# A three-stage kernel (windowed attention, then two MLPs): the attention work between the first MLP's products is gathered into 15 places a batch instead of 26

## The chip, the cores and the metric

The kernel runs on one core of a Trainium2 chip. The metric is the device time of one execution in microseconds (us); lower is better. The core has TensorE (PE: matrix products, written to the banks of PSUM), VectorE (DVE), ScalarE (ACT), GpSimd (POOL) and SyncE (SP, which here only issues transfers). Each engine works through its own list of instructions in order and waits on semaphores that other engines raise.

## What is computed

```python
for c in range(S // 32):                       # 4 batches, 8 heads, S = 768, D = 64
    q_c = q[:, :, 32*c : 32*c + 32]
    k_ctx, v_ctx = 16 keys to the left, the chunk, 8 to the right
    k_full = concat(mem_k, k_ctx);  v_full = concat(mem_v, v_ctx)
    a = softmax(q_c @ k_full.T / sqrt(D))
    out[:, :, 32*c : 32*c + 32] = a @ v_full
x = out as [3072, 512]
h = x @ w_in;  x = (h * clip(h + 3, 0, 6) / 6) @ w_out        # first MLP, 512 -> 2048 -> 512
h = x @ w_in2; x = max(0.01 * h, h) @ w_out2                  # second MLP
```

## The kernel before

**Products.** Each MLP half is a matrix product in a seven-product Strassen scheme. Every operand is split into a high and a low part, and a product is three matmuls for each half of the contraction: high by high, high by low, low by high. In the up phase (`up(m)`, m = 0 for the first MLP) a product is 6 matmuls of 128x384 (line 541). Time there is counted in slots: `for s in range(U_SLOTS)`, and all engines walk the same slots in their own lists. A block row J of the weights has its seven products (order `SEQ` = 1, 2, 6, 5, 7, 3, 4) at slots 7J, 7J+2, ..., 7J+12, so that two J overlap; from slot 7 on nearly every slot holds one product, and before it slots 1, 3 and 5 hold none. A batch takes 8 J, so 56 slots. ACT copies products out of PSUM (`snap1`, `snap2`, `snap5`) and bends them (`bend`), DVE adds (`sum_block`) and gates (`gate`), and later products wait for these sums.

**Attention.** A group is 64 queries with all heads; a batch has 12 groups (`GPS`). Batch 0's attention is done before the up phase. The attention of batch b+1 is done between the products of batch b, for b = 0, 1, 2. A group n goes through these steps:

- `scores(n)`, TensorE, line 478: 8 small products of queries and keys; waits for the keys' transfer and for `centred` of group n-1, since there is one bank for scores.
- `centre(n)`, DVE, one slot later: row maximum and subtraction (lines 833, 835); `exponentiate(n)`, ACT, two slots later (line 623); `normalise(n)`, DVE, three slots later (lines 841 to 849).
- `turn(n)`, TensorE, line 490: 4 transposes of the probabilities; waits for `probs_ready`.
- `turned(n)`, ACT, one slot after the turn: copies the turned probabilities out of PSUM to the single buffer `probs_T` (line 627).
- `mix(n)`, TensorE, line 501: 8 small products with the values; waits for `probs_T`. `evict_x(n)`, ACT, one slot later, takes the result (line 636).
- SP issues the load of group n+3's keys one slot after `scores(n)` and of its values one slot after `mix(n)`.

**What sets the places.** The table `STAGE_SLOT` gives the slot of each scores (S), turn (A) and mix (V) of a batch; `stages_at(s, lag, kinds)` asks it, and every engine uses it with its own lag. Before, S of groups 0 and 1 stand at slots 3 and 4, then A0, V0, A1, V1, ... follow at every 1.6 slots (6, 7, 9, 11, 12, 14, ... 41, 43), and S of group i+2 is done right behind V of group i. TensorE thus leaves its products 26 times a batch: 2 times for a group's scores alone, 12 times for a turn alone, 10 times for a mix with scores behind it, 2 times for a mix alone. Such a leave is called a visit here; it comes after the product of its slot.

Of the kernel before, what the change touches and what calls it, by code (L numbers as in the profile page):

```python
# [54 lines left out]
def product(s):  # L55

    for op in SEQ:
        if at(s, OFFSET[op]) is not None:
            return at(s, OFFSET[op]), op
    return None  # L60
# [21 lines left out]


GPS = 12
STAGES = [("S", 0), ("S", 1)]
for _i in range(GPS):
    STAGES += [("A", _i), ("V", _i)]
STAGE_SLOT = {st: 3 + (8 * n) // 5 for n, st in enumerate(STAGES)}
for _i in range(2, GPS):
    STAGE_SLOT["S", _i] = STAGE_SLOT["V", _i - 2]  # L90
ALONE = 2 + 4


def attention_mlp_mlp(nc, dims, qk_t, v_w, w_laid, x2_dram, g_dram, out):
    B, H, S, D, NMEM = dims
# [9 lines left out]
    with ExitStack() as ctx:  # L105
        def sem(name):
            return ctx.enter_context(nc.semaphore(name))
# [66 lines left out]
        mixed = sem("mixed")  # L174
# [60 lines left out]
        def group_slot(n):  # L235

            return n if n < 3 + ALONE else n % 3

        def group_round(n):
            return 1 if n < 3 + ALONE else (n - 9) // 3 + 2  # L240

        def qk_of(n):
            slot = group_slot(n)
            return qk[:, slot, :] if slot < 3 else first_qk[:, slot - 3, :]
# [5 lines left out]
        def probs_of(n):  # L250
            if n < GPS and n % 3 == 2:
                return probs_first[:]
            return probs[:, n % 3 if n < GPS else n % 2]

        def score_bank(n):
            return (SCORE_BANK, 4)[n % 2] if n < GPS else SCORE_BANK
# [56 lines left out]
        def stages_at(s, lag, kinds):  # L313

            found = []
            b, rest = divmod(s - lag, 7 * CH)
            if 0 <= b < NB - 1:
                for (kind, i), slot in STAGE_SLOT.items():
                    if slot == rest and kind in kinds:
                        found.append((kind, GPS * (b + 1) + i))  # L320
            return found
# [148 lines left out]
        def _(pe):  # L470
            def scores(n):
                pe.wait_ge(qk_loaded[group_slot(n)], 16 * group_round(n))
                if n >= 2:
                    pe.wait_ge(centred, n - 1 if n < GPS else n)
                src = qk_of(n)
                for h in range(H):
                    p, hh = divmod(h, 2)
                    last = nc.tensor.matmul(ps[hh * QT:(hh + 1) * QT, score_bank(n), p * KEYS:(p + 1) * KEYS],  # L478
                                            src[:, h * QT:(h + 1) * QT],
                                            src[:, H * QT + h * KEYS:H * QT + (h + 1) * KEYS], start=True, stop=True)  # L480
                last.then_inc(scored, 1)

            def turn(n):
                pe.wait_ge(probs_ready, n + 1)
                if n:
                    pe.wait_ge(probs_T_ready, n)
                else:
                    pe.wait_ge(ident_ready, 1)
                for p in range(PAIRS):
                    last = nc.tensor.transpose(ps[0:KEYS, TURN_BANK, p * P:(p + 1) * P], probs_of(n)[:, p, :], ident[:])  # L490
                last.then_inc(probs_turned, 1)

            def mix(n):
                pe.wait_ge(probs_T_ready, n + 1)
                pe.wait_ge(v_loaded[group_slot(n)], 16 * group_round(n))
                if n:
                    pe.wait_ge(x_done, n)
                for p in range(PAIRS):
                    for hh in range(2):
                        h = 2 * p + hh  # L500
                        last = nc.tensor.matmul(ps[hh * D:(hh + 1) * D, MIX_BANK, p * QT:(p + 1) * QT],  # L501
                                                v_of(n)[:, h * D:(h + 1) * D],
                                                probs_T[:, p, hh * QT:(hh + 1) * QT], start=True, stop=True)
                last.then_inc(mixed, 1)
# [41 lines left out]
            def up(m):  # L546
                for s in range(U_SLOTS):
                    if product(s):
                        u_product(m, *product(s))
                    if m == 0:  # L550
                        for kind, n in stages_at(s, 0, "SA"):
                            if kind == "A":
                                turn(n)
                            elif n % GPS < 2:
                                scores(n)
                        for _, n in stages_at(s, 0, "V"):
                            mix(n)
                            if n % GPS + 2 < GPS:
                                scores(n + 2)

            def d_waits(m, b, op):
                if op == 2:
# [51 lines left out]
            for m in range(2):  # L614
                up(m)
                for n in range(ND):
                    d_unit(m, n)

        @block.scalar
        def _(act):  # L620
# [3 lines left out]

            def turned(n):
                act.wait_ge(probs_turned, n + 1)
                nc.scalar.copy(probs_T[:].rearrange("p a b -> p (a b)"), ps[0:KEYS, TURN_BANK, :]).then_inc(  # L627
                    probs_T_ready, 1)

# [96 lines left out]
            def up(m):  # L726
                for s in range(U_SLOTS):
                    if m == 0:
                        for _, n in stages_at(s, 1, "A"):
                            turned(n)  # L730
# [77 lines left out]
            for n in range(GPS):  # L808
                turned(n)
                if n + 2 < GPS:  # L810
                    exponentiate(n + 2)
                evict_x(n)
                if n in (4, 8):
                    high_01(0, n // 8)
                    high_2(0, n // 8)
                if n in (6, 10):
                    high_S(0, n // 10)
# [299 lines left out]
```

## Time and profile before

| | us |
|---|---|
| median of 3 runs | 1107.72 (1105.01 to 1109.73) |
| the profiled execution, its own time | 1111.19 |
| its span, first to last instruction | 1109.4 |
| TensorE busy in it | 1066.8 (96%) |
| DVE, ACT, POOL busy | 856.0 (77%), 540.1 (49%), 114.5 (10%) |
| up phase of the first MLP begins; last mix | 59.0; 308.4 |

The rows below come from the one profiled execution, in microseconds from the span's start. Matmuls are pipelined: a row's duration is longer than the step from one start to the next, and the step is what a matmul costs in a row of them.

### The profile page before, as it was taken

How to read it: one execution, taken by the hardware profiler on the slowest of the kernel's cores; microseconds unless marked ns; L12 is line 12 of the kernel's file. 1: busy time of each engine (PE TensorE's matmuls, PEld its weight loads, DVE VectorE, ACT ScalarE, POOL GpSimd, SP SyncE). 2: the span in 40 equal slices, each digit the busy share in tenths (PEclk: the TensorE clock that was granted, in tenths of full speed). 3: DMA queues.
4: the chain of work that ended last, by engine and by line, in shares of the span. 5: the costliest groups of instructions: out<-in, count | busy, mean ns of one | idle time of the engine just before them, and what ended most of it. 6: DMA issues, size and time to landing. Idle time of an engine off the chain costs nothing.

```text
span 1109.4 us, 18731 instructions
## 1 busy us (share of the span) xinstructions
PE 1066.8 (96%) x7104; PEld 1036.2 (93%) x7104; DVE 856.0 (77%) x1307; ACT 540.1 (49%) x898; POOL 114.5 (10%) x134
## 2 busy tenths in 40 slices
PE   6889999999999899999999899999999899999998
PEld 5669989989999899999999899999999899999998
DVE  5789987787788995867777798575698976859593
ACT  2447765565567744444444454243355444444441
POOL 1122200000014410000000241000125100000000
PEclk9999999999999999999999899999999899999999
DMA  8436635535347736252522362434368352524301
GB/s 215 126 94 196 190 117 159 186 116 156 121 142 249 235 129 201 71 195 90 185 87 86 116 207 98 171 115 171 131 204 273 136 185 86 193 92 162 124 29 43
DMA packets 90632, 163.19 MB, mean 147 GB/s; under 512 B 8528, under 2 KB 74064, under 8 KB 90032
## 3 DMA queue, kind: packets, MB, share of 16 engines
q1 hardware_dynamic: 86512, 147.32, 40.7%
q10 hardware_dynamic: 4032, 14.68, 4.1%
q8 instruction: 57, 0.93, 0.4%
q14 instruction: 31, 0.25, 0.1%
HBM read 99.06 MB, written 62.91 MB: 146 GB/s over the span
## 4 chain that ended last, share of the span: by engine, by line
PE 84%; DVE 8%; DMA 3%; issue 2%; ACT 2%; POOL 0%; SPq 0%; ACTq 0%; DVEq 0%; POOLq 0%
PE ps L602 42%; PE ps L541 34%; PE ps L478 3%; PE ps L501 3%; PE ps L490 2%; DMA w_raw<-in_w_down 2%; DVE o_lo L885 2%; DVE s L922 1%; DVE g L929 1%; DMA first_qk<-in_qk_t 1%; DVE o_lo L891 1%; DVE w_lo L855 1%; DVE w_lo L866 0%; DVE x L881 0%; ACT w_hi L654 0%
## 5 line engine op out<-in xcount | busy, mean ns | idle before, releaser
L541 PE MATMUL ps<-o_hi,w_hi 128*128 128x384 f32 x896 | 313.4, 350 | 17.6 <-DVE s L922 8.0
L541 PE MATMUL ps<-o_hi,w_lo 128*128 128x384 f32 x896 | 304.4, 340 | 0.0
L541 PE MATMUL ps<-o_lo,w_hi 128*128 128x384 f32 x896 | 303.9, 339 | 0.0
L602 PE MATMUL ps<-o_hi,w_hi 128*128 128x384 f32 x896 | 300.8, 336 | 0.0
L602 PE MATMUL ps<-o_lo,w_hi 128*128 128x384 f32 x896 | 300.8, 336 | 0.0
L602 PE MATMUL ps<-o_hi,w_lo 128*128 128x384 f32 x896 | 300.6, 335 | 0.0
L891 DVE TENSOR_TENSOR o_lo<-G,o_hi 128x768 fp32r<-128x768 f32 x224 | 213.7, 965 | 108.9 <-ACT o_hi L686 108.7
L686 ACT CAST o_hi<-G 128x768 fp32r<-128x768 f32 x224 | 187.5, 838 | 220.6 <-PE ps L602 197.8
L541 PEld LDWEIGHTS ps<-o_hi,w_hi 128*128 128x128 f32 x896 | 171.1, 191 | 26.6 <-issue 11.2
L541 PEld LDWEIGHTS ps<-o_lo,w_hi 128*128 128x128 f32 x896 | 171.7, 192 | 0.0
L541 PEld LDWEIGHTS ps<-o_hi,w_lo 128*128 128x128 f32 x896 | 171.3, 191 | 0.0
L602 PEld LDWEIGHTS ps<-o_hi,w_hi 128*128 128x128 f32 x896 | 169.5, 189 | 0.0
L602 PEld LDWEIGHTS ps<-o_hi,w_lo 128*128 128x128 f32 x896 | 169.4, 189 | 0.0
L602 PEld LDWEIGHTS ps<-o_lo,w_hi 128*128 128x128 f32 x896 | 169.4, 189 | 0.0
L922 DVE TENSOR_TENSOR s<-s,ps 128x384 f32<-128x384 f32 x192 | 104.0, 550 | 70.8 <-PE ps L541 69.8
L460 POOL TENSOR_TENSOR w_sum<-w_raw 128x256 f32<-128x256 f32 x32 | 27.2, 849 | 749.5 <-DVE w_lo L860 384.2
L721 ACT ACTIVATE g<-s,half 128x384 f32<-128x384 f32 x96 | 57.9, 616 | 25.3 <-DVE s L922 25.0
L700 ACT COPY s<-ps 128x384 f32<-128x384 f32 x64 | 30.5, 477 | 70.4 <-PE ps L541 70.4
L627 ACT COPY probs_T<-ps 96x512 f32<-96x512 f32 x48 | 28.0, 583 | 52.6 <-PE ps L490 52.4
L929 DVE SCALAR_TENSOR_TENSOR g<-g,s 128x384 f32<-128x384 f32 x96 | 52.0, 557 | 1.5 <-ACT g L721 1.4
L940 DVE SCALAR_TENSOR_TENSOR g<-s 128x384 f32<-128x384 f32 x96 | 52.4, 578 | 0.0
L478 PE MATMUL ps<-qk 66*64 66x96 f32 x672 | 41.6, 274 | 10.6 <-DMA qk<-in_qk_t 9.4
(61 smaller groups left out, 1035.0 us busy)
## 6 DMA issues: line engine op xcount, KB each, us to landing
g_dram<-g SPq DMA_DIRECT2D x256, 192.0 KB, 2.1
G<-g_dram SPq DMA_DIRECT2D x128, 384.0 KB, 4.4
qk<-in_qk_t SPq DMA_DIRECT2D x42, 330.0 KB
w_raw<-in_w_down ACTq DMA_DIRECT2D x16, 512.0 KB, 5.1
v_win<-in_v_w SPq DMA_DIRECT2D x42, 192.0 KB, 4.2
w_raw<-in_w_up ACTq DMA_DIRECT2D x12, 512.0 KB, 3.7
x<-d SPq DMA_DIRECT2D x16, 384.0 KB, 2.3
x<-x SPq DMA_DIRECT2D x4, 1536.0 KB, 7.2
```

Of the source, the lines that this page charges most:

```text
L478: last = nc.tensor.matmul(ps[hh * QT:(hh + 1) * QT, score_bank(n), p * KEYS:(p + 1) * KEYS], src[:, h * QT:(h + 1) * QT], src[:, H * QT + ...
L501: last = nc.tensor.matmul(ps[hh * D:(hh + 1) * D, MIX_BANK, p * QT:(p + 1) * QT], v_of(n)[:, h * D:(h + 1) * D], probs_T[:, p, hh * QT:(hh ...
L541: last = nc.tensor.matmul(ps[:, u_bank(J, op), 0:TH], wt, ot, start=(n == 0 and op in (1, 2, 5)), stop=(n == 5), skip_group_check=True)
L602: last = nc.tensor.matmul(ps[:, banks.start + e, 0:TH], wt, ot, start=(fresh and c == 0 and i == 0), stop=(c == CH - 1 and i == 2), skip_g ...
L627: nc.scalar.copy(probs_T[:].rearrange("p a b -> p (a b)"), ps[0:KEYS, TURN_BANK, :]).then_inc(probs_T_ready, 1)
L686: nc.scalar.copy(o_hi[:, n % RING], g_block(b, ROLE[op], u)).then_inc(o_hi_ready, 1)
L700: nc.scalar.copy(s2[J % 2][:], ps[:, J % 3, 0:TH]).then_inc(snapped2, 1)
L721: nc.scalar.activation(g[:, n % 4, :], U_H[blk](J), ACT.Relu, bias=half[:], scale=1.0 / 6.0).then_inc(bent, 1)
L891: nc.vector.tensor_tensor(o_lo[:, n % RING], g_block(b, ROLE[op], u), o_hi[:, n % RING].bitcast(F32), ALU.subtract).then_inc(o_ready, 1)
L922: nc.vector.tensor_tensor(s, s, ps[:, bank, 0:TH], ALU.add).then_inc(summed[blk], 1)
L929: nc.vector.scalar_tensor_tensor(out=tile, in0=tile, scalar=1.0, in1=h, op0=ALU.min, op1=ALU.mult).then_inc(gated, 1)
L940: nc.vector.scalar_tensor_tensor(out=tile, in0=h, scalar=0.01, in1=h, op0=ALU.mult, op1=ALU.max).then_inc(gated, 1)
```

## The change

The table of slots is replaced by 15 visits a batch, at slots `3 + (20*j)//7` (3, 5, 8, 11, 14, 17, 20, 23, 25, 28, 31, 34, 37, 40, 43). Visit j does the turn of group j-2, then the mix of group j-3, then the scores of group j, as far as these groups exist in the batch. The mix of a group now stands behind the turn of the next one, while `probs_T` is one buffer; so ACT's copy of a turn into `probs_T` also waits until the mix of the group before has read it.

```diff
-STAGES = [("S", 0), ("S", 1)]
-for _i in range(GPS):
-    STAGES += [("A", _i), ("V", _i)]
-STAGE_SLOT = {st: 3 + (8 * n) // 5 for n, st in enumerate(STAGES)}
-for _i in range(2, GPS):
-    STAGE_SLOT["S", _i] = STAGE_SLOT["V", _i - 2]
+def visit(j):
+
+    return 3 + (20 * j) // 7
+
+
+STAGE_SLOT = {(kind, i): visit(i + ahead) for i in range(GPS) for kind, ahead in (("S", 0), ("A", 2), ("V", 3))}
...
                     if m == 0:
-                        for kind, n in stages_at(s, 0, "SA"):
-                            if kind == "A":
-                                turn(n)
-                            elif n % GPS < 2:
-                                scores(n)
+                        for _, n in stages_at(s, 0, "A"):
+                            turn(n)
                         for _, n in stages_at(s, 0, "V"):
                             mix(n)
-                            if n % GPS + 2 < GPS:
-                                scores(n + 2)
+                        for _, n in stages_at(s, 0, "S"):
+                            scores(n)
...
             def turned(n):
                 act.wait_ge(probs_turned, n + 1)
+                if n:
+                    act.wait_ge(mixed, n)
                 nc.scalar.copy(probs_T[:].rearrange("p a b -> p (a b)"), ps[0:KEYS, TURN_BANK, :]).then_inc(
```

**TensorE's list, in the middle of a batch.** Before, a turn (line 490) and the mix with scores (501, 478) have a product of six matmuls (or two products) between them:

```order
L541 MATMUL ps<-o_hi,w_lo 128x384
L490 MATMUL ps<-ident,probs 96x128 x4
L541 MATMUL ps<-o_hi,w_hi 128x384
L541 MATMUL ps<-o_lo,w_hi 128x384
L541 MATMUL ps<-o_hi,w_lo 128x384
L541 MATMUL ps<-o_hi,w_hi 128x384
L541 MATMUL ps<-o_lo,w_hi 128x384
L541 MATMUL ps<-o_hi,w_lo 128x384
L501 MATMUL ps<-probs_T,v_win 64x64 x8
L478 MATMUL ps<-qk 64x96 x8
L541 MATMUL ps<-o_hi,w_hi 128x384
```

In the changed kernel the three stand together, with two or three products up to the next such place:

```order
L541 MATMUL ps<-o_lo,w_hi 128x384
L541 MATMUL ps<-o_hi,w_lo 128x384
L490 MATMUL ps<-ident,probs 96x128 x4
L501 MATMUL ps<-probs_T,v_win 64x64 x8
L478 MATMUL ps<-qk 64x96 x8
L541 MATMUL ps<-o_hi,w_hi 128x384
L541 MATMUL ps<-o_lo,w_hi 128x384
```

The turn has moved down to the mix of the group before.

**DVE's list, at the start of the second batch's attention** (its groups 0 and 1; lines 833/835 are `centre`, 841 to 849 `normalise`, 885 the low part of an operand, 929 a gate). Before, the two centres stand one gate apart, and the low part and a gate come between them and the first normalise:

```order
L833 TENSOR_REDUCE row_max<-ps 128x4
L835 TENSOR_TENSOR probs<-ps,row_max 128x384
L929 SCALAR_TENSOR_TENSOR g<-g,s_69 128x384
L833 TENSOR_REDUCE row_max<-ps 128x4
L835 TENSOR_TENSOR probs<-ps,row_max 128x384
L885 TENSOR_TENSOR o_lo<-x,o_hi 128x768
L929 SCALAR_TENSOR_TENSOR g<-g,s_1_71 128x384
L841 TENSOR_REDUCE row_sum<-probs 128x4
L843 TENSOR_SCALAR row_sum<-row_sum 128x4
L847 RECIPROCAL row_inv<-row_sum 128x4
L849 TENSOR_TENSOR probs<-probs,row_inv 128x384
```

In the changed kernel (its line numbers in this part are one lower) the second centre stands right ahead of the first normalise:

```order
L832 TENSOR_REDUCE row_max<-ps 128x4
L834 TENSOR_TENSOR probs<-ps,row_max 128x384
L928 SCALAR_TENSOR_TENSOR g<-g,s_69 128x384
L884 TENSOR_TENSOR o_lo<-x,o_hi 128x768
L928 SCALAR_TENSOR_TENSOR g<-g,s_1_71 128x384
L832 TENSOR_REDUCE row_max<-ps 128x4
L834 TENSOR_TENSOR probs<-ps,row_max 128x384
L840 TENSOR_REDUCE row_sum<-probs 128x4
L842 TENSOR_SCALAR row_sum<-row_sum 128x4
L846 RECIPROCAL row_inv<-row_sum 128x4
L848 TENSOR_TENSOR probs<-probs,row_inv 128x384
```

The second centre has moved behind the low part and the gate; on TensorE the turn that waits for this normalise now has five products behind group 0's scores, where it had three.

## Rows read from the trace of the kernel before

**Rows 1.** The page: share of the span on the chain that ended last, by engine.

```profile
PE 84%; DVE 8%; DMA 3%; issue 2%; ACT 2%; POOL 0%; SPq 0%; ACTq 0%; DVEq 0%; POOLq 0%
```

**Rows 2.** Waits of TensorE, 60 to 320 us: us in total, times, longest.

```profile
PE ps L490 <- DVE probs L849: 5.5, 3, 2.0
PE ps L478 <- DVE probs L835: 1.2, 2, 0.6
PE ps L501 <- ACT probs_T L627: 0.5, 1, 0.5
```

**Rows 3.** Timeline of TensorE, first batch start: start, us, line, operation, [idle before].

```profile
68.73 0.69 PE L541 MATMUL ps<-o_hi,w_hi 128*128 128x384 f32 x1
...
72.98 1.09 PE L490 MATMUL ps<-ident,probs 128*96 128x128 f32 x4 [1.96 <-DVE probs L849]
...
78.25 0.69 PE L541 MATMUL ps<-o_hi,w_hi 128*128 128x384 f32 x1
...
81.94 0.52 PE L541 MATMUL ps<-o_hi,w_lo 128*128 128x384 f32 x1
...
84.74 0.34 PE L541 MATMUL ps<-o_hi,w_lo 128*128 128x384 f32 x1
```

**Rows 4.** Timeline of TensorE, turn visit, then mix-and-scores visit, mid-batch.

```profile
104.10 0.34 PE L541 MATMUL ps<-o_hi,w_lo 128*128 128x384 f32 x1
104.28 0.60 PE L490 MATMUL ps<-ident,probs 128*96 128x128 f32 x4
...
105.61 0.34 PE L541 MATMUL ps<-o_hi,w_lo 128*128 128x384 f32 x1
...
108.13 0.33 PE L541 MATMUL ps<-o_hi,w_lo 128*128 128x384 f32 x1
```

**Rows 5.** Timeline of TensorE: mix alone, 96 plain matmuls, scores alone, second batch's start.

```profile
132.01 0.34 PE L541 MATMUL ps<-o_hi,w_lo 128*128 128x384 f32 x1
...
133.88 0.33 PE L541 MATMUL ps<-o_hi,w_lo 128*128 128x384 f32 x1
...
138.62 0.34 PE L541 MATMUL ps<-o_lo,w_hi 128*128 128x384 f32 x1
...
154.92 0.34 PE L541 MATMUL ps<-o_hi,w_lo 128*128 128x384 f32 x1
...
156.99 0.34 PE L541 MATMUL ps<-o_hi,w_lo 128*128 128x384 f32 x1
157.92 0.88 PE L478 MATMUL ps<-qk 66*64 66x96 f32 x16 [0.60 <-DVE probs L835]
...
162.86 0.64 PE L490 MATMUL ps<-ident,probs 128*96 128x128 f32 x4 [1.77 <-DVE probs L849]
```

**Rows 6.** Timeline of DVE at the second batch's start.

```profile
157.69 0.55 DVE L929 SCALAR_TENSOR_TENSOR g<-g,s 128x384 f32<-128x384 f32 x1
158.84 0.56 DVE L833 TENSOR_REDUCE row_max<-ps 128x4 f32<-128x384 f32 x1 [0.60 <-PE ps L478]
...
159.91 0.95 DVE L885 TENSOR_TENSOR o_lo<-x,o_hi 128x768 fp32r<-128x768 f32 x1
160.77 0.55 DVE L929 SCALAR_TENSOR_TENSOR g<-g,s 128x384 f32<-128x384 f32 x1
161.24 0.55 DVE L841 TENSOR_REDUCE row_sum<-probs 128x4 f32<-128x384 f32 x1
...
162.24 0.56 DVE L849 TENSOR_TENSOR probs<-probs,row_inv 128x384 f32<-128x384 f32 x1
```

**Rows 7.** Stretches: length; PE, PEld, DVE, ACT, POOL busy (instructions); PEclk; DMA share, GB/s.

```profile
14.00:55.00 41.00, 36.46 (x382) 30.14 (x382) 30.93 (x70) 18.42 (x39) 3.13 (x4) 1.00 0.57 154
82.50:137.30 54.80, 54.32 (x551) 50.03 (x550) 51.82 (x107) 38.91 (x80) 12.37 (x16) 1.00 0.65 196
386.30:393.00 6.70, 5.75 (x18) 5.75 (x19) 6.70 (x11) 4.30 (x7) 0.00 (x0) 0.50 0.38 123
```

**Rows 8.** Timeline of TensorE, the matmul behind an idle time near 386 us.

```profile
387.25 0.69 PE L541 MATMUL ps<-o_hi,w_hi 128*128 128x384 f32 x1 [3.25 <-DVE s L922]
```

## The prediction

> **What bounds the kernel now.** I read the chain that ended last first: 84% of the span lies on TensorE [rows 1], so time is saved only where TensorE waits, or where its own steps get shorter. The change touches the first up phase alone, and the waits view there [rows 2] has only three groups, all about attention: turns that wait for normalised probabilities (5.5 us), scores that wait for the bank that the centre before them reads (1.2), a mix that waits for ACT's copy (0.5). That is 7.2 us of idle TensorE in 250 us; no transfer is among the releasers. The timelines say where. The three turn waits are the first turn of each batch: 1.96 us in the first [rows 3], 1.77 in the second [rows 5], and the third repeats the second. The scores of group 1 wait 0.60 us in the second [rows 5] and again in the third batch. So the waits sit at batch starts, where the pipeline of scores, centre, exponential, normalise and turn begins from empty; in mid-batch TensorE walks from visit to visit without idling. The stretches [rows 7] add a warning: from 82.5 to 137.3 us DVE is busy 51.82 of 54.80 us, so in the first batch it is nearly a second bound, with 3.0 us to give.
>
> **What a visit costs.** Plain matmuls step (154.92 - 138.62)/94 = 0.173 us [rows 5], six of them 1.04. Taking the time from the last matmul ahead of a visit to the sixth behind it, less 1.04: a turn alone 105.61 - 104.10 - 1.04 = 0.47; mix with scores 108.13 - 105.61 - 1.04 = 1.48 [rows 4]; mix alone 133.88 - 132.01 - 1.04 = 0.83; scores alone 156.99 - 154.92 - 1.04 = 1.03 [rows 5]. Mix and scores apart would be 1.86, so standing together saves them 0.38. What does a turn save by standing with them? The matmul ahead of it ends at 104.10 + 0.34 = 104.44, its last transpose at 104.28 + 0.60 = 104.88 [rows 4]; 0.44 of its 0.47 us are thus its own transposes, and only 0.03 is a cost of switching. Bounds: nothing below, 0.38 above, as for mix and scores; I take 0.03, since a turn stands in the stream of products almost like a product.
>
> **The sum of the visits.** A batch had 12 turns, 10 mixes with scores, 2 mixes and 2 scores alone: 5.64 + 14.80 + 1.66 + 2.06 = 24.16 us. Now it has 12 turns, of which 11 stand ahead of a mix and one ahead of scores only, 9 mixes with scores, 3 mixes and 3 scores without the other: 5.64 + 13.32 + 2.49 + 3.09 = 24.54, less 12 x 0.03 = 24.18. So fewer visits alone change nothing: 11 switches fewer a batch, but of the cheap kind, and one costly pairing lost. I put 0 for three batches.
>
> **The sum of the waits.** *Second and third batch.* Now slot 4 and 5's products follow group 0's scores before group 1's, and three more products before the first turn. From 156.99 [rows 5], the end of slot 4's matmul starts: slot 5 ends its starts at 158.03, scores follow from about 158.30 and last 0.88 to 159.18; three products behind them and the scores' 1.03 put the last start at 158.03 + 1.03 + 3.12 = 162.18 and the turn at 162.35. DVE: the gate at 157.69 as before, then at once the low part (step 160.77 - 159.91 = 0.86) and a gate (0.47), as the order now has them, up to 159.49; centre of group 1 (159.91 - 158.84 = 1.07) to 160.56; normalise of group 0 (162.24 + 0.56 - 161.24 = 1.56) to 162.12 [rows 6]. So the turn finds its probabilities 0.2 us early, and the scores of group 1 find the bank free (the centre of group 0 ended before the gate of 157.69). Both waits go: 2.37 us, twice, 4.7. That DVE list has little room: each 0.5 us by which it is later would give 0.3 back.
>
> *First batch.* TensorE steps here at half the speed: a matmul shows 0.52 us at 81.94 and 0.34 at 84.74 [rows 3], and 0.52 with 0.69 behind a pause is how rows look at the granted 0.50, the 1.2 GHz level, near 386 us [rows 7, 8]. The PEclk column reads 1.00 before 82 us too, as from 14 to 55 us [rows 7]; the steps contradict it, and I go by the steps. TensorE rose to 2.4 GHz right behind 81.94, in the first stretch of two products (12 matmuls from 78.25) that no visit or wait cut; single products between visits ahead of it had not done it. The change gives it an earlier and longer such stretch: slots 6, 7 and 8, 18 matmuls from 68.73, the same start as now. If it rises as now, by the end of the matmul of 81.94 (82.46, so 4.2 us into the stretch), at 72.9, then at (81.94 - 78.25)/11 = 0.335 us a step 12.6 matmuls are done by then, the other 5.4 take 0.94, up to 73.9; turn and scores 0.47 + 1.03 to 75.4; three products 3.12 to 78.5; turn and mix 1.30 to 79.8. The same work (slots 6 to 11, two turns, one mix, group 2's scores) ends now at 84.74 + 0.17 = 84.9. Gain 5.1 us, of which the 1.96 wait is a part: the first turn's probabilities, ready at 72.98 now, are not later by the new order. DVE must follow; with 3.0 us of idle in the 55 us behind it, and some before, I take 4.5. The 0.5 us of the mix that waited for ACT's copy goes too, since a mix now has two or three products between itself and its turn, not one or two.
>
> **The new wait.** ACT's copy of a turn now also waits for the mix of the group before, which stands right behind the turn: up to 0.83 us more. Queued behind it are the copies `snap` and bends of that slot; the next product that needs one is three slots (3.1 us) away, and ACT has 54.80 - 38.91 = 15.9 us idle in the first batch [rows 7]. Cost nothing; uncovered, it would be 33 x 0.83 = 27 us, which I hold for very unlikely. Key and value loads are issued at the same lags and a group now comes every 2.86 slots, not 3.2; no TensorE wait on a transfer stands in rows 2, and I give that nothing.
>
> **Sum.** 4.5 + 0.5 + 4.7 + 0 = 9.7 us. The profiled execution's own time of 1111.2 becomes 1101.5; it was 3.5 above the median of 1107.7, so for the median I say 1098.0.
>
> **Rivals.**
> - *The clock rises no earlier than now.* Then the 1.96 us of removed wait is worth half (the work that it lets in runs at half speed): 1.0 + 0.5 + 4.7 = 6.2, 1101.5. For it: nothing in the rows says what raised the clock except one stretch.
> - *The waits come back.* DVE, 95% busy in the first batch, doesn't follow, and its lists at the batch starts end 1 us later than worked out: first batch 1, later ones 2 x 1, in all 3 us: 1104.7. For it: the 0.2 us margin. Against it: mid-batch a turn now has 6 products (6.2 us) and a visit behind its scores, not 4 or 5.
> - *Switching is dearer than I read.* If a turn saves 0.18, half of what a mix saves, that is 33 x 0.15 = 5 more: 1093.
> - *The clock falls in the visits (slower).* A visit now holds about 1.9 us of small matmuls in one piece, where 1.48 was the longest. From 14 to 55 us TensorE ran nothing but such work, busy 36.46 of 41.00 [rows 7], and was still at the lower level at 81.94 [rows 3]; so this work doesn't raise the clock, and in longer pieces it might lower it. A low stretch of 6.7 us [rows 7] costs half, 3.4. It decides from three falls on (10 us); with one at every third of 33 full visits, 11 x 3.4 = 37, so 1107.7 - 9.7 + 37 = 1135. Against it: the fall near 386 us came with 3.25 us of idle TensorE [rows 8], and a visit has none. The Trainium skill, "TensorE: Matmul & The Clock Gate", Part 4 (PE-mode transpose), says that transposes don't count as TensorE activity as matmuls do, so that the full clock doesn't engage for them. By that rule the longer visits are the likelier to lose the clock, and the time would be this rival's 1135 instead of 1098; the trace agrees as far as the 41 us of attention go, and no run here shows a fall in a visit.
>
> **How the numbers follow.** My forecast has 45%, the late clock 20%, returning waits 18%, dearer switches 9%, falling clock 8%. About 0.5% (5.5 us) is what a measurement of this kernel can tell from no change: faster begins under 1102.2. Faster: 45 + 9 + some 12 of the late clock's 20 = 66; slower 9, with a little for an unseen wait; the rest, 25, within. The range leaves out the falling clock, and takes in the dearer switches and the returning waits with 1 and 2 us to spare: 1092 to 1107. The forecast's own range is 1095 to 1101.
>
> **What the profile after would show.** Right: no wait of a turn on L848 over 0.3 us in the first up phase; matmuls of 0.34 us by about 73 us; the last mix near 298.7 instead of 308.4; six matmuls and a full visit taking 1.04 + 1.9 us. Wrong: turns that still wait at batch starts, DVE releasing sums late at 80 to 137 us, steps of 0.32 us behind visits, a full visit over 2.1 us.

## The result, and the profile after

The changed kernel takes 1099.93 us (median of 6 runs, 1098.22 to 1102.05), the kernel before 1107.74 beside it (6 runs, 1105.01 to 1109.94). The ratio is 0.9928, with a 95% interval of 0.991 to 0.9946: 7.8 us, or 0.7%, faster. The profiled execution took 1099.4 us with a span of 1097.6.

The waits of TensorE from 60 to 320 us (us in total, times, longest) answer to [rows 2]:

```profile
PE ps L478 <- DVE probs L834: 1.7, 2, 1.5
PE ps L541 <- DVE s L921: 0.6, 1, 0.6
```

The group of the turns (5.5 us before) is gone, and so is that of the mixes. The scores' group stands a little higher, 1.7 for 1.2 us, but nothing of it is left at the later starts; 1.46 us of it is one wait in the first batch:

```profile
66.96 1.49 PE L478 MATMUL ps<-qk 66*64 66x96 f32 x16 [1.46 <-DVE probs L834]
```

The second group is one wait at 317.80 us, behind the attention; the kernel before has it too, at 328.09, outside the window of [rows 2].

The second batch's start, TensorE, where [rows 5] had 0.60 and 1.77 us of idle time:

```profile
149.94 0.88 PE L478 MATMUL ps<-qk 66*64 66x96 f32 x16
...
152.78 0.34 PE L541 MATMUL ps<-o_hi,w_lo 128*128 128x384 f32 x1
153.05 0.88 PE L478 MATMUL ps<-qk 66*64 66x96 f32 x16
...
156.93 0.34 PE L541 MATMUL ps<-o_hi,w_lo 128*128 128x384 f32 x1
157.11 0.60 PE L490 MATMUL ps<-ident,probs 128*96 128x128 f32 x4
```

No bracket behind the second scores or the turn: nothing idles. DVE in the same place, answering to [rows 6]:

```profile
152.90 0.95 DVE L884 TENSOR_TENSOR o_lo<-x,o_hi 128x768 fp32r<-128x768 f32 x1
153.77 0.55 DVE L928 SCALAR_TENSOR_TENSOR g<-g,s 128x384 f32<-128x384 f32 x1
154.24 0.55 DVE L832 TENSOR_REDUCE row_max<-ps 128x4 f32<-128x384 f32 x1
...
156.29 0.56 DVE L848 TENSOR_TENSOR probs<-probs,row_inv 128x384 f32<-128x384 f32 x1
```

The normalise ends at 156.29 + 0.56 = 156.85, the turn starts at 157.11: 0.26 us to spare.

Where each batch ends is read from its last mix. These are the last mixes of the three batches, first of the profile of the kernel before that the rows ahead come from, then of the changed kernel (the 308.4 in the table ahead is the start of the first product behind the last mix; the changed kernel has 298.14 there):

```profile
137.73 0.69 PE L501 MATMUL ps<-probs_T,v_win 96*64 96x64 f32 x16
222.76 0.69 PE L501 MATMUL ps<-probs_T,v_win 96*64 96x64 f32 x16
307.79 0.69 PE L501 MATMUL ps<-probs_T,v_win 96*64 96x64 f32 x16
```

```profile
132.47 0.69 PE L501 MATMUL ps<-probs_T,v_win 96*64 96x64 f32 x16
215.00 0.69 PE L501 MATMUL ps<-probs_T,v_win 96*64 96x64 f32 x16
297.53 0.69 PE L501 MATMUL ps<-probs_T,v_win 96*64 96x64 f32 x16
```

Second and third batch take 85.03 us each before and 82.53 after: 2.50 us gained in each. The first ends 5.3 us earlier (5.0 when taken from the up phase's first matmul, which itself came 0.3 earlier). That is 10.3 us up to the last mix, and 11.8 between the two profiles; the other 1.5 lie behind the attention, in work that the change does not touch. The medians are 7.8 apart, so this pair of profiles flatters the change: by the 0.3 and 1.5 us that lie outside the attention, and by some 2 us in the first batch (below).

A full visit in the changed kernel, TensorE, answering to [rows 4]: turn, mix and scores, from the last matmul ahead to the eighteenth behind:

```profile
83.57 0.34 PE L541 MATMUL ps<-o_hi,w_lo 128*128 128x384 f32 x1
83.74 0.60 PE L490 MATMUL ps<-ident,probs 128*96 128x128 f32 x4
84.27 0.69 PE L501 MATMUL ps<-probs_T,v_win 96*64 96x64 f32 x16
84.78 0.83 PE L478 MATMUL ps<-qk 66*64 66x96 f32 x16
...
88.63 0.34 PE L541 MATMUL ps<-o_hi,w_lo 128*128 128x384 f32 x1
```

88.63 - 83.57 - 18 x 0.1734 = 1.94 us, against 0.47 + 1.48 = 1.95 apart. The merging as such saves 0.01 us a visit.

### The profile page after: what moved, and what is told of

It is laid out like the page before. It is cut to its first block, busy times and chain, and to the rows that moved or that the text cites. A ratio compares the mean times of both kernels' runs of the same rounds, so it can differ in the third digit from the quotient of the medians.

```text
span 1097.6 us, 18778 instructions
## 1 busy us (share of the span) xinstructions
PE 1060.3 (97%) x7104; PEld 1033.5 (94%) x7104; DVE 852.5 (78%) x1307; ACT 537.6 (49%) x898; POOL 111.8 (10%) x134
## 4 chain that ended last, share of the span: by engine, by line
PE 82%; DVE 9%; DMA 3%; issue 2%; ACT 2%; POOL 1%; SPq 0%; ACTq 0%; DVEq 0%; POOLq 0%
PE ps L599 42%; PE ps L541 33%; PE ps L478 3%; PE ps L501 2%; DMA w_raw<-in_w_down 2%; PE ps L490 2%; DVE o_lo L884 1%; DVE s L921 1%; DVE g L928 1%; DMA first_qk<-in_qk_t 1%; DVE w_lo L865 1%; DVE w_lo L859 1%; DVE o_lo L890 1%; DVE w_lo L854 1%; ACT w_hi L653 0%
## 5 line engine op out<-in xcount | busy, mean ns | idle before, releaser
L626 ACT COPY probs_T<-ps 96x512 f32<-96x512 f32 x48 | 27.9, 581 | 51.9 <-PE ps L501 37.3
```

## The experiments

Theory: the gain is the waits at the three batch starts; fewer visits are worth nothing. Rivals: it is the number of visits; it is the clock's earlier rise in the first batch. Each kernel ran on the same chip as the runs of before beside it, so the ratios are what is compared. A ratio is the measured one, with its interval, and not exactly the quotient of the two medians: in the first four experiments the medians lie 0.7 to 1.1 us further apart than the gains given here, which follow the ratios. Where a batch's length is given below, it is from the last mix of one batch to that of the next, as above; for the first batch it is from the up phase's first matmul to the first matmul behind its last mix.

**The new table in the first batch only.**

```diff
-for (kind, i), slot in STAGE_SLOT.items():
+for (kind, i), slot in (STAGE_SLOT if b == 0 else OLD_SLOT).items():
```

`OLD_SLOT` is the table of before.

> The 15-visit table for the first batch's attention alone, the 26-place table of before for the second and third. Theory (the gain is the waits at the three batch starts, 5.0 us in the first batch with its earlier clock, 2.4 each in the other two): 5.0 us under before, 1102.7. Rival (it is the number of visits, equal in every batch): a third of 7.8, 1105.1. Rival (only the clock's earlier rise, in the first batch): nearly all of it, 1100.

1105.38 us for 1109.47 of before, ratio 0.9969 (0.9957 to 0.9981), 3.4 us. The lengths of its batches are 74.41, 85.03 and 85.02, the changed kernel's in the first and before's in the others. The waits of its second batch are back as they were (the third's too):

```profile
153.17 0.88 PE L484 MATMUL ps<-qk 66*64 66x96 f32 x16 [0.59 <-DVE probs L840]
158.10 0.64 PE L496 MATMUL ps<-ident,probs 128*96 128x128 f32 x4 [1.74 <-DVE probs L854]
```

So the gain belongs to each batch's own start. The first batch gave 3.4 us here, not 5.0. By its time alone this run is nearer to the rival's third (2.6 us) than to the theory's 5.0; whether it is the visits is left to the runs with an early and a late start.

**The new table in the second and third batch only.** The same edit with the two tables swapped.

> The other way round: the first batch's attention by the 26-place table, the second and third by the 15-visit one. Theory: 2 x 2.5 us under before, 1102.7, with the waits of 1.77 and 0.60 us gone and the 1.96 of the first batch back. Rival (number of visits): two thirds of 7.8, 1102.5, so this run doesn't part these two by its time, but by the place of the gain. Rival (the clock in the first batch): 1107.7.

1102.64 us, ratio 0.9948 (0.993 to 0.9966), 5.8 us; both later batches 82.53 us. The clock in the first batch is out as the whole of the gain: two thirds of it lie where the clock never changes (granted 1.00 from 138 to 298 us). Of the waits only the first batch's are left, 2.0 us of the turn and 0.5 of a mix; that batch took 78.8 us.

**15 visits, but with an early start.**

```diff
-    return 3 + (20 * j) // 7
+    return (3, 4, 6)[j] if j < 3 else 9 + (34 * (j - 3)) // 11
```

> 15 visits a batch as in the changed kernel, but with the first three at slots 3, 4 and 6, where before had its first scores and first turn, and the others spread from 9 to 43. Theory: the waits at the batch starts return (0.6 + 1.8 us in the second and third batch, 2 us at low clock in the first) and the merged visits give nothing: 1106 to 1109. Rival (fewer visits are the gain): 1100.

1107.53 us, ratio 0.9989 (0.9974 to 1.0003): the merged visits stay, and the gain goes but for 1.2 us, which the interval doesn't part from nothing. Later batches take 85.18 us, 0.15 more than with the 26 visits of before. The waits of before are back in this run's profile, 1.8 and 0.6 us in each later batch and the longest in the first, as these two groups (total, times, longest) show:

```profile
PE ps L490 <- DVE probs L848: 6.6, 3, 3.1
PE ps L478 <- DVE probs L834: 2.5, 3, 1.3
```

**26 places, but with a late start.**

```diff
-STAGE_SLOT = {(kind, i): visit(i + ahead) for i in range(GPS) for kind, ahead in (("S", 0), ("A", 2), ("V", 3))}
+STAGE_SLOT = {("S", 0): 3, ("S", 1): 5}
+for _i in range(GPS):
+    STAGE_SLOT["A", _i], STAGE_SLOT["V", _i] = 8 + 3 * _i, 9 + 3 * _i
+for _i in range(2, GPS):
+    STAGE_SLOT["S", _i] = STAGE_SLOT["V", _i - 2]
```

> 26 places a batch as before (turns stand alone, a mix with scores behind it), but with the first scores at slots 3 and 5 and the first turn at 8, so that five products lie between group 0's scores and its turn; after that a turn and a mix every three slots. Theory: the waits at the batch starts go without any merging: 1099 to 1102, a little more if mixes wait for ACT's copy, one product behind their turn. Rival (fewer visits are the gain): 1107.

1100.30 us, ratio 0.9926 (0.9908 to 0.9945), the changed kernel's gain with as many visits as before. Later batches take 82.35 us, 0.18 less than with 15 visits. (In the first batch its mixes wait 2.4 us for ACT's copy.) This run and the one ahead of it decide between the theory and the rival of fewer visits: each has one half of the change, and the late start alone has all of the gain.

**The turn between mix and scores.** The three loops of a visit in the order mix, turn, scores.

> The changed kernel with the turn between mix and scores in a visit, not ahead of both. Theory (a turn stands in TensorE's stream like a product, and it is mix beside scores that saves 0.38 us): the 27 pairs are cut, 27 x 0.38 = 10 us more than the changed kernel, 1110, and a visit of 2.3 us instead of 1.92. Rival (any attention pieces that stand together share the switch): a visit stays at 1.9 us, 1100.

1105.91 us for 1108.77, ratio 0.9974 (0.9964 to 0.9985), so it gives back 5 of the 8 us. A visit, from the last matmul ahead of it to the eighteenth behind:

```profile
167.79 0.34 PE L541 MATMUL ps<-o_hi,w_lo 128*128 128x384 f32 x1
168.06 0.69 PE L501 MATMUL ps<-probs_T,v_win 96*64 96x64 f32 x16
168.68 0.64 PE L490 MATMUL ps<-ident,probs 128*96 128x128 f32 x4
169.25 0.88 PE L478 MATMUL ps<-qk 66*64 66x96 f32 x16
...
173.13 0.34 PE L541 MATMUL ps<-o_hi,w_lo 128*128 128x384 f32 x1
```

173.13 - 167.79 - 3.12 = 2.22 us, 0.28 more than 1.94: most of the 0.38 expected. What saves TensorE a switch is mix beside scores; a turn between them takes it away. The later batches cost 84.95 us, 2.4 more than the changed kernel's; the first loses only 0.9, since TensorE isn't its bound (below).

**Mix, scores, turn.** Two runs. The first made every centre wait for the turn of two groups before:

```diff
...
                 if n >= 2:
                     dve.wait_ge(centred, n - 1)
+                    dve.wait_ge(probs_turned, n - 1)
```

> The changed kernel with mix, scores, turn in this order in a visit. ACT's copy of a turn then finds the mix of the group before already done; in exchange the centre of a group waits for the turn right behind its scores, since both use one of the two buffers of probabilities (0.44 us later). Theory (the new wait of ACT's copy is hidden): the same as the changed kernel, 1100, within 2 us. Rival (ACT's wait costs): up to several us faster than the changed kernel.

1106.15 us, ratio 0.9977 (0.9966 to 0.9989). That wait also held up batch 0's attention, and the up phase began at 65.38 us, not 58.7. As a test of ACT's wait this run failed; its later batches took 81.65 us. The second run has the wait only for groups of the up phase (`if n >= GPS`):

> Mix, scores, turn in a visit once more, with the centre's wait for the turn in the first up phase alone; the earlier run had it from the start, and its up phase began 6.7 us late. Theory (ACT's new wait is hidden; a turn as the last of a visit costs TensorE 0.08 us less, as the earlier run's second and third batch showed with 81.65 us for 82.53): 1 to 2 us under the changed kernel beside it, about 1098.5. Rival (the centre's later start costs DVE more than TensorE gains): as the changed kernel or slower.

1100.03 us, ratio 0.9923 (0.9904 to 0.9942); the changed kernel, run again beside the same runs of before, 1100.18 with 0.9934 (0.9914 to 0.9953). The later batches gain 0.88 us each, the first loses 0.6 (75.0), and by time the two kernels can't be told apart. In the changed kernel ACT's copy is released last by the mix (line 501) 25 times from 60 to 320 us, 37.3 us in all, which includes its waits for the turn itself; in this order it waits for its own turn alone. No more than 0.9 us a batch came of the whole edit, all of it in TensorE's own steps (11 visits at 0.08 us, by the rows of the last experiment): the new wait of the change is hidden.

**The scores of group 0 one slot earlier in the first batch**, with the 26 late places in the other two.

```diff
+FIRST_SLOT = dict(STAGE_SLOT)
+FIRST_SLOT["S", 0] = 2
...
```

> In the first batch the 15-visit table with group 0's scores one slot earlier (slot 2), in the second and third the 26 places with a late start. Theory: the scores of group 1 no longer wait in the first batch (1.5 us in the changed kernel's profile), and the other batches take 82.35 us instead of 82.53: 1.9 us under the changed kernel, 1098. If the first batch's wait depends on the clock alone, nothing: 1100.

1100.22 us, ratio 0.9921 (0.9905 to 0.9937). The scores' wait of 1.5 us is not in the profile (0.9 us in all, 0.5 the longest), but that isn't the edit's doing: the profile of the new table in the first batch alone, with the scores where the change has them, shows the same 0.9 and 0.5. In both TensorE was at 1.2 GHz until about 72 us (steps of 0.32 us) and came to these scores later, so the wait hangs on the clock, as the last case of the expectation has it. It cost nothing that can be seen: the first batch takes 74.38 us in the profile with the wait, 74.36 here and 74.41 there. Something else sets this batch.

**Both kernels again, for the first batch.** Before twice more, with one profile each:

> The kernel before once more, for its profile: does the first batch's stretch take the same 79.4 us when the clock rises elsewhere? If its rise behind 82 us belongs to the order of the work, it rises there again; if it depends on the run, it moves, and the stretch with it, by up to half of the time it moves.

> The kernel before a third time, for its profile: the first turn of the first batch starts at 72 to 73 us again, since DVE's normalise sets it, wherever the clock rises; the first batch takes 77.6 to 79.4 us.

and the changed kernel, timed:

> The changed kernel once more, timed on the same chip as the run beside it. The second and third batch take 82.53 us again. First batch: if the time of the turn is set by DVE and not by the clock, 74.4 us again wherever the clock rises; if by the clock, between 73 and 77.

The first batch of before takes 79.4, 77.6 and 76.1 us in the three profiles; the changed kernel's 74.38 and 74.40 (and 74.41 with the new table there alone). In before the first turn starts at 72.98, 72.05 and 72.51, which is 14.0, 13.5 and 13.5 us behind the up phase's first matmul: it hardly moves, while the clock does. TensorE in before's third profile, to be held against [rows 3]:

```profile
63.27 0.88 PE L478 MATMUL ps<-qk 66*64 66x96 f32 x16
67.27 0.88 PE L478 MATMUL ps<-qk 66*64 66x96 f32 x16 [1.85 <-DVE probs L835]
72.51 0.64 PE L490 MATMUL ps<-ident,probs 128*96 128x128 f32 x4 [3.12 <-DVE probs L849]
...
73.45 0.52 PE L541 MATMUL ps<-o_hi,w_lo 128*128 128x384 f32 x1
...
77.23 0.34 PE L541 MATMUL ps<-o_lo,w_hi 128*128 128x384 f32 x1
```

The scores take 0.88 us a group there, so TensorE was at 2.4 GHz by 63 us, 19 us earlier than in [rows 3]. Ahead of the turn this brought waits of 1.85 and 3.12 us in place of 1.96, and a start half a us earlier: DVE's normalise sets that start. Behind the turn the clock fell again, as the matmul of 0.52 us at 73.45 shows, until 77 us here and until 80 in the second profile; in the first it had not risen yet. So TensorE was late with its products behind the turn, most of all in the first profile, and DVE waited for them: from 74 to 83 us DVE is busy 6.30, 7.32 and 8.55 of 9.00 us in the three profiles, and 8.73 in the changed kernel. There DVE then sets the whole batch. Its waits from 63 to 129 us in the changed kernel:

```profile
DVE o_lo L884 <- ACT o_hi L673: 0.9, 1, 0.9
```

in the first profile of before:

```profile
DVE s L922 <- PE ps L541: 3.1, 3, 1.4
DVE o_lo L885 <- ACT o_hi L674: 0.9, 1, 0.9
DVE row_max L833 <- PE ps L478: 0.8, 2, 0.4
DVE g L929 <- ACT g L721: 0.5, 1, 0.5
```

and in its third, beside the same 0.9:

```profile
DVE s L922 <- PE ps L541: 0.6, 1, 0.6
DVE g L929 <- ACT g L721: 0.5, 1, 0.5
DVE row_max L833 <- PE ps L478: 0.3, 1, 0.3
```

After the change DVE waits for nobody but ACT, once; before, it waited 4.4 us more in the first profile, 2.8 in the second and 1.4 in the third. These waits are nearly the gain of the first batch in each pair of profiles: 5.0, 3.2 and 1.7 us. That DVE sets the changed kernel's first batch rests on these waits. Its steady length says less: in all the profiles with the new table there TensorE spent 11 to 13 us of the batch at 1.2 GHz, though not at the same places.

**The best of the orders.** The changed kernel's order in the first batch, mix, scores, turn in the other two, with the centre's wait for the turn from group 24 on.

```diff
+groups = stages_at(s, 0, "A") + stages_at(s, 0, "V") + stages_at(s, 0, "S")
+later = bool(groups) and groups[0][1] >= 2 * GPS
+for kind, n in sorted(groups, key=lambda g: ("VSA" if later else "AVS").index(g[0])):
...
```

> The changed kernel in the first batch, where DVE is the bound; mix, scores, turn in the second and third, where TensorE is. Theory: 74.4 us in the first batch, 81.65 in the other two, so 1.8 us under the changed kernel: about 1098.3. Rival (the turn as the last piece costs DVE in these batches too): 82.5 us and no gain.

1097.44 us (6 runs, 1096.62 to 1098.77), ratio 0.99 (0.988 to 0.992): 11.3 us under the 1108.75 of before beside it, where the changed kernel, run on other occasions, had 0.9928 and 0.9934. Its batches took 74.40, 81.65 and 81.64, as expected. A visit of a later batch, from the last matmul ahead of it to the eighteenth behind:

```profile
166.72 0.34 PE L541 MATMUL ps<-o_hi,w_lo 128*128 128x384 f32 x1
...
171.70 0.34 PE L541 MATMUL ps<-o_hi,w_lo 128*128 128x384 f32 x1
```

171.70 - 166.72 - 3.12 = 1.86 us, 0.08 less than 1.94. The two orders did not run side by side, so how much it is ahead of the changed kernel rests on the batches' 1.8 us, and the intervals of the ratios overlap a little.

## Why the prediction was right, point by point

The prediction was 1098.0 us in a range of 1092 to 1107; 1099.93 was measured. The sum was 9.7 us, and the medians give 7.8. Where each step stands:

- **The waits at the later batches' starts**: 4.7 us said, 5.0 measured (2 x 2.50). The hand-made timetable held to a tenth: the turn was to find its probabilities 0.2 us early and found them 0.26 early. The run with an early start, which puts these waits back under the merged visits, and the run with a late start, which takes them away without merging, show that it is they.
- **Fewer visits change nothing**: 0 said, and the full visit costs 1.94 us, where 1.92 was worked out. Shown by the same two runs; 15 visits even take 0.15 (early start) and 0.18 us (late start) more a batch than 26.
- **The turn saves next to nothing by adjoining**: 0.03 said, 0.01 measured in the order of the change. As the last piece of a visit it does save 0.08, and between mix and scores it costs 0.28; the bound of 0.38 that I gave was nearly reached, with the other sign.
- **ACT's new wait is hidden**: right. The order in which ACT's copy doesn't wait for a mix brings nothing beyond TensorE's own steps, and in the changed kernel TensorE waits for ACT nowhere from 60 to 320 us.
- **The first batch**: this term was mis-sized. 4.5 + 0.5 us were said, from one profile, in which it was 5.0 indeed. But over the runs it is less: the medians leave 7.8 - 5.0 = 2.8, the run with the new table in that batch alone 3.4, and the three profiles of before give 5.0, 3.2 and 1.7. The step that failed is "if it rises as now, 4.2 us into the stretch", and with it the gain of 5.1 us as time that TensorE saves: where TensorE's clock rises isn't a property of the order alone. In three profiles of one and the same kernel it rose behind 82 us in one, and had risen by 63 us in the other two, where it fell again at 73. What hardly moves is DVE: it sets the first turn in before, and the whole batch after the change. The prediction had DVE as the cap of this term (4.5 for 5.1), which is the right engine with the wrong room: what the change can win there is the time that DVE waited for others in before, 4.4 us in the profile that the prediction was made from and less in the other two.
- **The step from the profile to the median**: the profiled execution of before lay 3.5 us above the median, and the prediction took the 3.5 off as if they lay elsewhere. In part they are this same first batch: between the slowest and the fastest profile of before, 5.1 us apart, 3.3 lie there. So a median execution can be expected to have less to win than that profile. Against the medians the first batch's term is 2.2 us too big and the later batches' 0.3 too small: together the 1.9 us by which the forecast came out low, inside its range.
- **The rivals.** The clock did not fall in the full visits: from 74 to 298 us of the changed kernel's profile the granted clock is 1.00, with visits of 1.94 us. Its one fall there came in the first batch's second scores, behind the wait of 1.46 us, and brought the steps of 0.32 us that had been named as a sign of being wrong. (The rival's 1135 counts 33 full visits; with scores there are 27, and at one fall in three that is 9 falls, about 31 us.) The late clock, rated at 1101.5, is nearest in its number; but its condition wasn't met, since with the new table there the clock rose by 74 us at the latest in every profile, and its mechanism, that the removed wait is worth half, isn't what the waits of DVE show. Returning waits came only in the first batch, at the scores, and cost nothing there.

## What to carry to other kernels

When small work is woven into a saturated engine's stream, look for the idle time at the places where the woven pipeline starts from empty: giving its first pieces a few more products of lead can be worth all that a new schedule brings, as it was here. Merging visits pays only where neighbours share the way they use the engine, so price each pair from the rows (here mix beside scores 0.3 to 0.4 us, turn beside either 0.01 to 0.08). And take a stretch whose length differs between two profiles of one kernel as not yet understood: ask which engine's times stand still, and don't price a gain from one of the two alone.

## What the runs showed of the hardware

The PEclk column (the granted clock) reads 1.00 up to the first fall of the clock in these profiles, also where steps of 0.32 us show 1.2 GHz; the rises ahead of it are not in it, and have to be read from the steps. In the changed kernel's profile the clock had risen by 64 us and fell again; the stretches (length; PE, PEld, DVE, ACT, POOL busy; PEclk; DMA) read:

```profile
64.00:67.00 3.00, 1.54 (x16) 1.13 (x11) 2.96 (x6) 2.69 (x6) 0.00 (x0) 1.00 0.37 104
67.20:73.80 6.60, 6.60 (x33) 6.38 (x31) 6.46 (x12) 3.53 (x7) 0.37 (x1) 0.50 0.27 83
```

Ahead of the fall TensorE was busy 1.54 of 3.00 us, with a wait of 1.46 us in it; it then stayed at 1.2 GHz for 6.6 us in which it was busy throughout. I had expected a fall only behind a wait as long as the 3.25 us of [rows 8]. The length of the wait alone doesn't tell: in before's third profile TensorE waited 1.85 us for the same scores and ran them at the upper level behind it (0.88 us at 67.27); it fell behind the next wait, of 3.12 us, and was back by 77 us. In the changed kernel the fall cost nothing that can be seen (74.38 us with it, 74.40 in its other profile, where TensorE stayed at 1.2 GHz until 71 us), since DVE was the bound.
